# Three dummy matmuls ahead of the first scores, and nine one-hot slot tiles built ahead of the gates, in a kernel of attention and two expert layers

**Profile.** One profiled execution on the slowest core, in us unless ns is written; L12 is line 12 of the kernel. 1 busy time (PEld: TensorE's weight loads), 2 busy tenths in 40 slices (PEclk: granted clock), 3 DMA queues, 4 the chain that ended last, 5 costly groups with the idle time before them and its releaser, 6 DMA issues.

```text
span 402.5 us, 7590 instructions
## 1 busy us (share of the span) xinstructions
PE 380.3 (94%) x2851; PEld 341.9 (85%) x2851; DVE 260.4 (65%) x462; ACT 171.5 (43%) x217; POOL 82.7 (21%) x79
## 2 busy tenths in 40 slices
PE   4999998899999999999899989999999999999990
PEld 4888887689899989998688988989989898998980
DVE  2876875849999888986586557464564746466430
ACT  2445443414423443351354436455544645554400
POOL 4010000320544323231600321402104040210100
PEclk9999999999999999999999999999999999999997
DMA  8999996389999999529299968666748666610100
GB/s 256 362 380 380 353 341 245 93 306 400 390 388 389 387 389 370 191 93 352 76 362 387 375 199 264 200 228 229 251 140 280 209 212 192 239 67 0 52 26 8
DMA packets 56242, 101.22 MB, mean 251 GB/s; under 512 B 6661, under 2 KB 18821, under 8 KB 56080
## 3 DMA queue, kind: packets, MB, share of 16 engines
q1 hardware_dynamic: 46432, 85.87, 60.4%
q0 software_dynamic: 4416, 11.18, 8.1%
q10 hardware_dynamic: 5360, 3.70, 3.0%
HBM read 89.58 MB, written 12.73 MB: 254 GB/s over the span
## 4 chain that ended last, share of the span: by engine, by line
PE 84%; DMA 6%; DVE 2%; issue 2%; ACT 1%; POOL 0%; SPq 0%; DVEq 0%; POOLq 0%; ACTq 0%
PE ps_h L1351 36%; PE ps_y L1377 27%; PE ps_s L1193 3%; PE ps_u L1205 3%; PE ps_o L1226 3%; PE ps_r L1239 3%; PE ps_y L1393 3%; PE ps_t L1322 3%; PE ps_o L1218 2%; DMA flags<-fits 2%; DMA fits<-flags,slot_row 1%; DMA xg<-x_rows,slot_id 1%; DMA table<-in_consts 1%; DMA xg<-x_rows,slot_in 1%; DVE slots L877 1%
## 5 line engine op out<-in xcount | busy, mean ns | idle before, releaser
L1001 DVE TENSOR_TENSOR w_lo<-raw,w_hi 128x2048 fp32r<-128x2048 f32 x48 | 109.1, 2288 | 23.2 <-ACT w_hi L701 20.4
L701 ACT CAST w_hi<-raw 128x2048 fp32r<-128x2048 f32 x48 | 90.4, 1905 | 4.3 <-PE ps_y L1377 3.0
L1012 DVE SCALAR_TENSOR_TENSOR h_lo<-ps_h,h_hi 128x512 fp32r<-128x512 f32 x48 | 33.1, 690 | 61.8 <-ACT h_hi L710 61.8
L1377 PE MATMUL ps_y<-w_hi,h_hi 128*128 128x512 f32 x176 | 70.8, 402 | 0.0
L710 ACT ACTIVATE h_hi<-ps_h 128x512 fp32r<-128x512 f32 x48 | 28.7, 598 | 94.6 <-PE ps_h L1351 94.6
L1377 PE MATMUL ps_y<-w_hi,h_lo 128*128 128x512 f32 x176 | 68.8, 391 | 0.0
L1377 PE MATMUL ps_y<-w_lo,h_hi 128*128 128x512 f32 x176 | 68.7, 390 | 0.0
L1351 PEld LDWEIGHTS ps_h<-x_f,raw 128*128 128x128 f32 x512 | 58.4, 192 | 1.3 <-issue 0.7
L1351 PE MATMUL ps_h<-x_f,raw 128*128 128x128 f32 x512 | 58.7, 275 | 0.3 <-ACT x_f L706 0.3
L1351 PE MATMUL ps_h<-x_hi,w_hi 128*128 128x256 f32 x256 | 41.3, 284 | 0.3 <-ACT x_hi L706 0.2
L1351 PE MATMUL ps_h<-x_lo,w_hi 128*128 128x256 f32 x256 | 41.2, 283 | 0.0
(11 more groups left out here) (161 smaller groups left out, 424.3 us busy)
## 6 DMA issues: line engine op xcount, KB each, us to landing
raw<-in_moe_w SPq DMA_DIRECT2D x64, 1024.0 KB, 7.5
q_t<-in_q_cols SPq DMA_DIRECT2D x16, 192.0 KB, 6.5
k_t<-in_k_cols SPq DMA_DIRECT2D x16, 192.0 KB, 6.5
x_rows<-rows ACTq DMA_DIRECT2D x8, 384.0 KB, 5.7
k_in<-in_k_rows SPq DMA_DIRECT2D x15, 192.0 KB, 6.7
v_in<-in_v_rows SPq DMA_DIRECT2D x15, 192.0 KB, 6.8
out<-zero SPq DMA_DIRECT2D x1, 2816.0 KB, 21.5
w_wide<-w_next SPq DMA_DIRECT2D x1, 2048.0 KB, 14.7
```

The source lines that it names most:

```text
L701: nc.scalar.copy(w_hi[c], raw[:, 4 * job.par + c, :]).then_inc(hi_done[c], 1)
L1001: nc.vector.tensor_tensor(w_lo[c], raw[:, 4 * job.par + c, :], w_hi[c].bitcast(F32), ALU.subtract).then_inc(lo_done[c], 1)
L1012: nc.vector.scalar_tensor_tensor(out=h_lo[:, cols], in0=ps_h[:, g % 2, :], scalar=0.0, in1=h_hi[:, cols].bitcast(F32), op0=ALU.max, op1=AL ...
L1377: last = pe.matmul(ps_y[:, t, :], ht, wt, start=(fb == 0 and z == 0), stop=(fb == 2 * QB - 1 and z == 2))
```

**Old kernel.**

- median of 3 runs: 404.83 us
- lowest, highest: 402.80, 406.15 us
- the profiled execution's own time: 404.35 us
- its span, first to last instruction: 402.5 us
- mean granted TensorE clock: 0.993
- TensorE busy, VectorE busy, ScalarE busy: 94%, 65%, 43%

**Task.**

```python
for t in range(S):                       # attention, S = 768
    state = gamma * state + k[t] (outer) v[t]
    y[t] = scale * q[t] @ state
# first expert layer
do_compute = x @ w_skip > 0
logits = x @ w_gate; e = argmax(logits); gate = softmax(logits)[e]
out = x + gate * (relu(x @ w1[e]) @ w2[e])     # rows with do_compute, others: x
# second expert layer: the same without the skip and without "x +",
# and only the first `capacity` tokens of each expert
```

**Modification.** Two edits. On TensorE, three dummy matmuls into `ps_r` (a bank that the kernel first uses in `turn_rows(0)`) stand behind the wait for `zeros_set` and ahead of `scores(0)`. On VectorE, `place(0, range(0, EARLY))` with its wait for `rank_ready` is moved from behind `gates(0, EARLY)` to ahead of the wait for `exp_done[0]`. The two waits are the same as before and so is every other instruction.

```diff
             dve.wait_ge(hot_ready[0], 1)
             route.put(carry(0, EARLY))
             ranks(0, EARLY, route, 1)
+            dve.wait_ge(rank_ready, 1)
+            place(0, range(0, EARLY))
             dve.wait_ge(exp_done[0], 1)
             gates(0, EARLY, route)
-            dve.wait_ge(rank_ready, 1)
-            place(0, range(0, EARLY))
             sum_logits(2 * B - 1)
             dve.wait_ge(logits_copied, 2 * B)
             choose(EARLY, G, route)
...
             pe.wait_ge(zeros_set, 1)
+            keep_clock(ps_r, 3)
 
             def scores(n):
```

**Estimate beforehand.** The prediction took TensorE, busy 94% of the span, and its low clock at the start as the bound. 404.35 - 0.8 (tiles) - 0.9 (earlier clock) = 402.65 us, range 401.0 to 405.0.

**Effect.** About level: a run takes 0.49% less time than it did.

| | before | changed |
|---|---|---|
| median | 403.75 us (12 runs) | 401.77 us (12 runs) |
| lowest, highest | 402.80, 406.15 us | 401.00, 403.45 us |
| ratio of the runs | | 0.9951, 95% interval 0.9934 to 0.9968 |
| profiled execution, its span | 404.35, 402.5 us | 401.76, 400.0 us |

The changed kernel is 2.0 us faster (1.3 to 2.7 by the interval). That is inside the predicted range, 0.9 us under the forecast of 402.7. With nine more runs the median of before came down from 404.83 to 403.75 us.

The account below looks back on a forecast made before the run.

Parts of the forecast that it names:

- What bounds the kernel: Whole kernel: TensorE, busy 94%, and its clock level; time gained before the first expert at 82.42 us arrives whole.
- The moved tiles: Join of attention and first expert: tiles fill VectorE's 3.11 us hole; -0.8 us, bounds -0.6 and -1.07.
- every step is one behind the other up to the gather: Join, from `count_before` to the gather: all steps shift alike, so the gather starts at 75.7 instead of 76.47 us.
- The dummies' cost: Start, ahead of `scores(0)`: dummies end by 4.3 us, before k lands; cost nothing, even with up to 1.1 us of delay.
- What the dummies bring: First attention steps: if the clock rises earlier, 0.9 us remain after waits for loads; put slightly above even.
- B: Start: the clock's rise stays where it was, only the tiles pay; 403.55 us, chance 0.35.
- case A: Start and join: both edits pay, 0.8 and 0.9 us; 402.65 us, chance 0.46.
- Rival E: Start: timed executions had a later clock rise than the traced one, dummies remove that too; 401.3 us, chance 0.08.
- The ceiling of 0.9 us: First attention steps: `past_outputs(2)` at 18.33 us can't start before 17.45, capping the early clock's gain at 0.9 us.
- The sum: Whole profiled execution: 404.35 less 0.8 for tiles and 0.9 for dummies gives 402.65 us.

Follow-up runs that it names:

- tiles_only: Only the nine one-hot tiles moved, no dummies, against the kernel before (plus one register operation): 402.40 us, ratio 0.9965.
- both: Moved tiles and three dummies, against the kernel before, plus one register operation bounding the window count: 402.60 us, ratio 0.9968.
- six_tiles_again: Six dummies and the moved tiles, against the kernel before, a second set of runs: 401.24 us, ratio 0.9938.
- dummies_only: Only the three dummies added to the kernel before (plus one register operation), tiles unmoved: 402.41 us, ratio 0.9972.
- dummies_again: The three dummies alone against the kernel before, repeated on another stretch of runs: 402.78 us, ratio 0.9977.
- tiny_only: Three dummies of 2 columns in place of 256, alone, against the kernel before: 403.12 us, ratio 0.9999.
- look_b: One more single traced execution of the three dummies alone, tiles unmoved, against the kernel before: 402.27 us.
- six_tiles: Six dummies in place of three, with the moved tiles, against the kernel before: 400.80 us, ratio 0.9939.
- control: The kernel before with only one more register operation bounding the count of windows per layer: 403.80 us, ratio 1.0004.

**Why the prediction was right, point by point.**

**What bounds the kernel.** Right. The 0.8 us gained at the join arrived whole: from `x_f` to the flags it is 135.4 us in both first traces, and behind the flags 169.1.

**The moved tiles.** Forecast -0.8 us; the distance fell by 0.80 us in the change's trace and by 0.79 in `tiles_only` and `both`. The steps were the forecast's too: `sum_logits` waits for `lg_parts`, and TensorE's transposes are what is late next. `sum_logits` started 0.30 us after the start of `lg_parts` and not 0.22, so its gain was 1.29 - 0.30 = 0.99 and not 1.07 us, which cost nothing since TensorE was later still. What I had wrong is the link behind: "every step is one behind the other up to the gather" is true to the gather's issue. The start of the first expert hung on the gather in the first trace of before alone. In all thirteen other traces TensorE's own dummies (L1181 or the same line in the experiments, x12) end last, and the tiles' gain passed through because these dummies too are released by the same chain. `tiles_only` measured 1.4 us (0.7 to 2.1), which holds the 0.8.

**The dummies' cost.** Nothing, as forecast: `scores(0)` starts at 4.6 to 4.8 us with three dummies and without. Six delay `scores(0)` to 5.5 to 6.75 us; `updates(0)` then start at 7.2 to 7.7, within the 6.8 to 7.8 of the traces without. In `six_tiles_again` they cost something: `k_dec(0)` began at 6.28 us, 0.03 later than in the first trace, and `updates(0)` at 7.57 in place of 7.11, behind `scores(0)`. The early clock repays it.

**What the dummies bring.** The forecast took it that the clock rises early (0.9 us off), at little over even, and B that it does not. In the traced execution of the changed kernel B held, and in five of the other six traces with three dummies as well. In the seven the last `lg_parts` came at 70.8 us on average, 0.5 later than in the four traces without; their first loads had landed later by as much (`decay_k(0)` at 6.9 against 6.4). In the timings the dummies are worth 0.9 to 1.1 us, in two comparisons (0.2 to 1.9 by their intervals). So case A named the size of the gain rightly, and that was luck as far as is known: its mechanism, a rise that then stays, is not in any of the seven traces with three dummies; one has a rise that doesn't last. Rival E is half seen: a rise later than in the first trace occurs without dummies (13.3 us in `tiles_only`), but three dummies did not take it away (about 13 us in `dummies_only`, `both` and `dummies_again`). How the gain of three dummies arises in the executions without a trace is open: the profiled ones were among the slowest of their kernel in three of four sets. What is shown is that an unbroken run-up, six dummies, brings the clock up in each of three traces and is worth 1.25 us (0.7 to 1.8), and that the same place filled with six instructions of 2 columns is not (`tiny_only`). The ceiling of 0.9 us was worked out from loads that happened to land as in one trace; the traces with six dummies put it at 0.85 to 1.2, by whether `tiles_only` with its late loads is counted.

The Trainium skill, in TensorE: Matmul & The Clock Gate, "Why this matters for your kernels", asks for continuous work. The six dummies agree. `look_b`, up at 4.79 us after three dummies and a hole, shows that it is not always needed, and its fall after a hole of 1.45 us that the rise is then not safe. `six_tiles` kept the clock through holes of 0.80 and 0.86 us. That the point of the rise differs from one execution to the next, as the page says under "The HAM clock gate", the traces confirm: by the durations it lay at about 11.2, 11.5, 11.8 and 13.3 us without dummies or with the tiny ones, and in the four traces of the one program with three dummies alone it lay at about 11 and twice at about 13, and once before 4.79. Part of this is that `updates(0)` began at different times.

**The sum.** 404.35 - 0.8 - 0.9 = 402.65 was forecast for the profiled execution, and 401.76 came. It hit to 0.9 us, by other terms than its own, which is luck: -0.8 from the tiles, -2.0 from two transfers that happened to be late in the trace of before, and +0.3 from the start and the rest. The medians are the fairer test: 2.0 us measured on the first set, 1.3 on the second, 1.7 forecast.

**A faster version**: six dummies and the moved tiles, 2.5 us (0.6%) below the kernel before in two sets (0.9939 and 0.9938). Of its twelve executions the slowest took 402.58 us, while the changed kernel with three dummies spread up to 403.45 and, with the bounded count, 404.60, and 406.36 in one single execution. The two were not timed side by side, and their intervals against the kernel before overlap (0.9921 to 0.9958 and 0.9934 to 0.9968); within one set six dummies alone lie 1.0 us below three by the medians (401.82 and 402.78).

**What to carry to other kernels.**

Work that needs nothing but an early result belongs ahead of a wait, but its gain is not its own length: follow the next input (here 1.55 us became 1.0), then the next engine (0.8). To bring TensorE's clock up during the first loads, fill the time without a hole up to the first work that counts, beyond the first, uncritical matmuls if need be. That worked in three traces of three; a run-up with holes worked early in one trace of seven and then lost the clock again. And before a difference of two traces is explained, look whether the stretches in which it lies also differ between two traces of the same kernel.

**What the runs showed that I had not expected.**

The same first loads land up to 2 us apart: `updates(0)` began at 6.76 to 8.80 us, and in the four traces of one program, three dummies alone, at 7.18 to 8.37. The granted clock is shown as 1.00 until its first change, also while the matmuls run at the lower level (1.00 over 5 to 10 us in `control`, where `updates(0)` take 1.65 us), so a low start does not show in the mean that is given with a run, and a fall does (0.987 in `look_b`). Of two indirect gathers issued one behind the other by GpSimd, one takes 1.0 us and one 1.98 to 3.05 us, and which of them it is differs between executions. Where it is the first, as in three of 14 traces, the exchange of flags takes 16.3 us in place of 15.1 to 15.3.
